# Token mixer: the token rows' two parts added by VectorE, in place of an identity product on TensorE

### What is the reference?

```python
def _moe2_ref(x, w_tok1, w_tok2, w_ch1, w_ch2):      # x: (2, 768, 320)
    xt = x.transpose(0, 2, 1)
    h = np.maximum(xt @ w_tok1, 0.0) @ w_tok2        # hidden width 256
    u = x + h.transpose(0, 2, 1)
    h2 = np.maximum(u @ w_ch1, 0.0) @ w_ch2          # hidden width 1536
    return (u + h2).astype(np.float32)
```

### What was edited?

The identity product of the low part is dropped from `tok2`, and with it the fp32r identity. VectorE adds high and low part into `u` ahead of each tile's residual, and the residual reads `u` and waits for that add. In the later loop the add of tile n+1 stands behind `uT_lo(n-1)`. The wait of the first `expo` step is for the same count of constants as before.

```diff
-        ident_r = sb("ident_r", [P, P], F32R)
...
+        x2_sum_ok = sem("x2_sum_ok")
...
-        NCONST = 4
+        NCONST = 3
...
-            nc.gpsimd.tensor_copy(ident_r[:, :], ident[:, :]).then_inc(consts, 1)
...
+            def x2_whole(n):
+
+                for m in range(TM):
+                    after_pe(dve, ("tok1", n // CHUNKS, m))
+                after_read(dve, ("x2", n))
+                nc.vector.tensor_tensor(u[:, n, :], as_f32(x2[0][:, n, :]), as_f32(x2[1][:, n, :]), ALU.add)                    .then_inc(x2_sum_ok, 1)
+
             def residual(n):
 
                 key = ("tok2", n)
+                dve.wait_ge(x2_sum_ok, n + 1)
                 ps = wait_filled(dve, key)
-                nc.vector.tensor_tensor(u[:, n, :], ps[:, 0:D], as_f32(x2[0][:, n, :]), ALU.add).then_inc(free(key), 1)
+                nc.vector.tensor_tensor(u[:, n, :], ps[:, 0:D], u[:, n, :], ALU.add).then_inc(free(key), 1)
...
                     if key[0] == "tok1":
                         h1_lo(key)
                     else:
+                        x2_whole(key[1])
                         residual(key[1])
...
             for n in range(NEARLY):
                 uT_lo(n)
+            x2_whole(NEARLY)
             for n in range(NEARLY, NT):
                 residual(n)
                 if n > NEARLY:
                     uT_lo(n - 1)
+                if n + 1 < NT:
+                    x2_whole(n + 1)
...
-                        pe.wait_ge(consts, NCONST - 1)
+                        pe.wait_ge(consts, NCONST)
...
-                    terms.append((ident_r[:, :], x2[1][:, n, :]))
                     products(ps[:, 0:D], terms).then_inc(full(key), 1)
```

### What did one profiled run look like?

One profiled execution on the slowest core, in us unless ns is written; L12 is line 12 of the kernel. 1 busy time (PEld: TensorE's weight loads), 2 busy tenths in 40 slices (PEclk: granted clock), 3 DMA queues, 4 the chain that ended last, 5 costly groups with the idle time before them and its releaser, 6 DMA issues.

```text
span 347.7 us, 7554 instructions
## 1 busy us (share of the span) xinstructions
PE 339.3 (98%) x2900; PEld 301.9 (87%) x2900; DVE 195.6 (56%) x450; ACT 167.1 (48%) x380; POOL 66.1 (19%) x93
## 2 busy tenths in 40 slices
PE   8999999999899999999999999999999999999996
PEld 3788888898789889888889998889989899998986
DVE  7799999867986877878864355311214121141213
ACT  8566778566677775765764465412111121111210
POOL 3665444140111120000024444110000000000000
PEclk9999999999999999999999999999999999999999
DMA  6788636100311510220003424000002000020002
GB/s 168 215 264 248 209 108 150 48 0 2 90 48 46 138 47 2 66 73 1 2 2 90 130 60 128 4 2 0 0 2 75 2 0 0 2 75 2 0 0 75
DMA packets 12322, 22.38 MB, mean 64 GB/s; under 512 B 1408, under 2 KB 8672, under 8 KB 12288
## 3 DMA queue, kind: packets, MB, share of 16 engines
q1 hardware_dynamic: 12288, 21.92, 22.3%
HBM read 17.59 MB, written 1.97 MB: 56 GB/s over the span
## 4 chain that ended last, share of the span: by engine, by line
PE 84%; DVE 9%; issue 3%; ACT 3%; DVEq 0%; POOL 0%; ACTq 0%; POOLq 0%
PE psS L1738 18%; PE psB L1434 18%; PE psBcell L1434 14%; PE psS L1434 8%; PE psBcell L1657 3%; PE psBcell L1640 3%; PE psS L1461 3%; PE psB L1657 2%; PE psBcell L1488 2%; PE psB L1640 2%; PE psB L1579 2%; PE psBcell L1479 1%; DVE qs L1195 1%; PE psS L1541 1%; PE psB L1510 1%
## 5 line engine op out<-in xcount | busy, mean ns | idle before, releaser
L1738 PE MATMUL psS<-w_ch_hi,rT_lo 128*128 128x320 f32 x144 | 44.5, 309 | 0.0
L1738 PE MATMUL psS<-w_ch_lo,rT_hi 128*128 128x320 f32 x144 | 44.4, 309 | 0.0
L1738 PE MATMUL psS<-w_ch_hi,rT_hi 128*128 128x320 f32 x144 | 44.3, 308 | 0.0
L1421 DVE SCALAR_TENSOR_TENSOR rT_lo<-psB,rT_hi 128x512 fp32r<-128x512 f32 x18 | 12.5, 692 | 51.3 <-ACT rT_hi L1022 51.3
L1421 DVE SCALAR_TENSOR_TENSOR rT_lo<-psBcell,rT_hi 128x512 fp32r<-128x512 f32 x18 | 12.5, 692 | 45.4 <-ACT rT_hi L1022 45.4
L1022 ACT ACTIVATE rT_hi<-psB 128x512 fp32r<-128x512 f32 x18 | 10.8, 599 | 52.1 <-PE psB L1434 52.1
L919 ACT ACTIVATE pr<-psS,negmax 128x768 f32<-128x768 f32 (+5 forms) x48 | 30.1, 639 | 11.0 <-issue 6.3
L1022 ACT ACTIVATE rT_hi<-psBcell 128x512 fp32r<-128x512 f32 x18 | 10.8, 599 | 49.7 <-PE psBcell L1434 49.7
L647 POOL TENSOR_TENSOR w_ch_lo<-raw,w_ch_hi 128x640 fp32r<-128x640 f32 (+1 forms) x10 | 16.8, 1676 | 72.6 <-ACT w_ch_hi L761 72.4
L1434 PE MATMUL psS<-ks,qs 128*128 128x512 f32 (+3 forms) x128 | 29.2, 353 | 0.4 <-DVE qs L1195 0.4
L1281 DVE TENSOR_REDUCE negmax<-psS 128x1 f32<-128x768 f32 (+5 forms) x48 | 27.6, 616 | 2.5 <-PE psS L1630 2.5
(11 more groups left out here) (325 smaller groups left out, 871.3 us busy)
## 6 DMA issues: line engine op xcount, KB each, us to landing
kq<-in_k_q SPq DMA_DIRECT2D x24, 160.0 KB
ks<-ks SPq DMA_DIRECT2D x6, 384.0 KB, 4.3
vone<-in_v SPq DMA_DIRECT2D x12, 164.0 KB, 5.0
knat<-in_kn SPq DMA_DIRECT2D x12, 160.0 KB, 3.7
sig<-in_og SPq DMA_DIRECT2D x6, 320.0 KB, 5.4
raw<-in_w_ch SPq DMA_DIRECT2D x6, 320.0 KB, 2.9
out_x<-fin SPq DMA_DIRECT2D x12, 160.0 KB, 1.9
raw<-in_w_tok SPq DMA_DIRECT2D x4, 384.0 KB, 3.2
```

The lines of the kernel that those rows point to most:

```text
L1421: nc.vector.scalar_tensor_tensor(rT[t % RR][1][:, :], ps[:, :], 0.0, as_f32(rT[t % RR][0][:, :]), ALU.max, ALU.subtract).then_inc(free(key ...
L1738: last = nc.tensor.matmul(ps[:, 512 * (a % 2):512 * (a % 2) + D], lw, rw, start=(mm == 0 and j == 0), stop=(mm == CM - 1 and j == 2))
```

### How fast was the old version?

| | before |
|---|---|
| median of 3 runs | 349.35 us (349.29 to 349.44) |
| profiled execution, its own time | 349.51 us |
| its span | 347.7 us |
| PE busy | 339.3 us (98%) |
| DVE busy | 195.6 us (56%) |
| ACT busy | 167.1 us (48%) |
| POOL busy | 66.1 us (19%) |
| granted TensorE clock | 1.0 of full speed |

### What was expected?

TensorE was taken to bound the kernel where the change acts, until the two-tile loop takes over and delays the first channel product 1.2 us. 349.35 + 1.2, slightly lowered for overlap of waits, gave 350.45 us; range 349.1 to 351.1.

### What happened to the run time?

The kernel now needs 1.4% more time.

| | before | after |
|---|---|---|
| median | 349.39 us (349.29 to 350.18) | 354.50 us (354.03 to 354.66) |
| ratio to before | | 1.0139 (95% interval 1.0121 to 1.0157) |
| span of the profiled execution | 347.7 us | 352.9 us |

A forecast was written before the change was run, and what follows sets the result against it.

The forecast's parts named there:

- the direction: Whole kernel: slower by over 0.2% had chance 0.66, within 0.2% 0.25, faster by over 0.2% 0.09.
- 0.52 us each: VectorE's twelve 128x320 adds: 0.48 us estimated from a 128x256 one of 0.43, 0.52 with the residual's wait.
- the loop over two tiles: From tile 4 on, uT_lo, residual, transposes, uT_lo: the add lengthens a round from 2.54 to 3.06 us, overtaking TensorE.
- the way to tile 4: Tiles 0 to 3: 0.59 us gained; tile 4's add shrinks the lead before its residual to 0.07 us.
- 1.8 us of TensorE work: Twelve token tiles: one product fewer in each, 12 x 0.147 us of TensorE work gone.

### Why the prediction had the direction and missed the size

**The main cause.** The kernel became 5.1 us slower (349.4 to 354.5), and 4.0 of it are adds held by GpSimd and what followed from that. With VectorE's twelve instructions left in their places but each reading one SBUF operand, GpSimd unchanged, the kernel took 350.46 us; with the two-operand adds and GpSimd writing without reading it took 350.91. Five of the twelve adds took 0.81 to 1.83 us instead of 0.48, each ending 0.35 us (once 0.36) after a GpSimd subtraction.

This is what the Trainium skill states in "SBUF — State Buffer", section "Who interferes with whom": a VectorE instruction with two SBUF inputs contends with a GpSimd instruction that reads SBUF, not with one that only writes, because the second input comes through a read interface they share. The runs agree: 1.83 us beside a subtraction, 0.48 beside a memset, 0.48 with one SBUF operand.

**The step that failed** is the price "0.52 us each" for an add. It was taken from a 128x256 subtraction, 0.43 us, that ran with GpSimd idle, and charged to all twelve. For seven of them it was right, 0.48 us and the wait. But the profile before showed GpSimd subtracting from 204.93 to 206.49, exactly where tile 4's add was to go, and the prediction, which said that the adds read all from SBUF, never laid them on GpSimd's timeline. The price of meeting it stood in the profile before as well: a VectorE instruction of 128x328 with two SBUF operands, 0.49 us at its shortest, took 1.77 us beside a GpSimd instruction and ended 0.35 us after it. What failed is thus a wait that the sum had at nothing, worth 4.0 us.

**Where the 4.0 us went**, from the trace after against the trace with GpSimd only writing (their first channel products lie 3.8 us apart, once the 0.17 us by which the two traces differ at 184 us are added). Up to tile 4's transposes 1.7 us, of which 1.35 is the hold of tile 4's add. Then 0.9 us that I put down to TensorE's clock, a reading of the two traces that no run isolates: tile 4's transposes to tile 6's took 4.02 us against 3.08. Then 1.2 us up to the first channel product, with two adds held 0.5 us each. The clock is a consequence, not a cause of its own: after the 2.50 us stop it was granted at 0.50 of full speed between 208 and 210 us, 1.2 GHz, and products were 0.27 us apart. With the adds of tiles 4 and 5 alone moved away from GpSimd, stop and low clock both went and the kernel took 351.91 us, 2.6 less.

**Right: the loop over two tiles.** The prediction said that the add enters a loop `uT_lo`, residual, transposes, `uT_lo`, makes it 3.06 us a round, and that the loop then takes over from TensorE. With no adds held, the round measured 3.08 us (207.25 to 210.33). From tile 4's transposes to the first channel product the kernel before took 9.02 us; the forecast made that 1.27 us longer, and it was 1.27 us longer with one SBUF operand (205.75 to 216.04) and 1.30 with GpSimd only writing. The kernel was 1.1 to 1.6 us slower than before, where 1.1 was forecast. With GpSimd only writing, taking the adds out of that loop as well (tiles 4 and 5 earlier, tiles 6 to 11 left out) brought the time from 350.91 to 349.16 us. So the direction was right for the reason that the prediction gave; that its 350.45 us meets the 350.46 of adds that are not held within 0.01 is luck, since the way to tile 4, below, was off by 0.24.

**Half right: what the removed products are worth.** The prediction had 1.8 us of TensorE work, counted 0.59 of it for tiles 0 to 3 and let the rest be lost to the loop. Without products and without adds the kernel gained 0.6 us (348.76). Measured from the same product near 184 us, 0.49 us of it was there at tile 4's transposes and 0.05 more at the first channel product, so the products of tiles 6 to 11 were worth next to nothing. But the reason for the loss in tiles 6 to 11 was another: even without adds a tile took 1.34 us, against 1.36 before, which the trace puts down to a shorter loop through ScalarE (transposes, `uT_hi`, the next tile's `ud`, its transposes). TensorE was fully busy there, but that loop was only 0.02 us a tile behind it, so removing 0.147 us gave 0.02.

**Wrong by less: the way to tile 4.** Dropping the products of tiles 0 to 3 was to bring VectorE to tile 4's add 0.59 us sooner, the add was to take 0.52 of it, and TensorE's start there would come 0.07 us sooner than before. Measured from the same product near 184 us, with no add held VectorE reached the `uT_lo` ahead of it 0.36 us sooner with one SBUF operand and 0.22 with GpSimd only writing, not 0.59. The add then cost 0.51 us, as forecast, and tile 4's transposes came 0.17 and 0.30 us later than before. In the kernel as changed nothing arrived at all (that `uT_lo` came 0.08 us later), with the adds of tiles 1 and 2 held for 1.73 and 0.81 us.

In sum, by medians: the products' removal -0.6 us, the adds at 0.48 us each +1.7 (350.46 less 348.76), holds and clock +4.0, together +5.1.

### What carries over to other kernels?

Before an elementwise operation is moved to VectorE, look where its operands lie. If both are in SBUF, lay it on GpSimd's timeline of the profile before: here its price was 0.48 us, or up to 1.35 us more beside a GpSimd subtraction of 1.53, and an operation that reads one operand from PSUM did not pay this here. Look at the longest of a group of like instructions too, not only at one of them: 1.77 us among ten whose median was 0.62 told it before the change. An engine that is 19% busy can still stand in the one place that matters.

And a product on a TensorE that is 100% busy in its stretch may cost next to nothing: follow the loop through the other engines at the tile rate, with the product taken out, before counting it as gain.

### What did the runs show of the hardware that was not expected?

- A VectorE add of 128x320 with two SBUF operands, started 0.05 us after a GpSimd subtraction of 1.53 us, took 1.83 us; it ended 0.35 us after GpSimd, as did the others that were held (once 0.36). The GpSimd subtractions of 128x640 kept their length (1.53 to 1.57 us, before 1.55 to 1.58): there only VectorE paid. The second of the pair at 192 us, which began beside a held add, took 1.94 us, before 1.85. An add that was running when GpSimd's began (209.53, GpSimd at 209.94) took its 0.48 us.
- A GpSimd memset of the same tile, about as long in total, held no add (12 adds, 479 to 485 ns).
- After one stop of TensorE of 2.50 us the granted clock fell to 0.50 (208 to 210 us); after stops of 1.15 and 1.37 us in these runs it was 1.00.
